# Moving the operand-splitting steps of the next z chunk to other places in the mixing loop

### What is the reference?

```python
def _moe2_ref(x, w_theta, w_tok_r, w_tok_i, w_ch):
    theta = x @ w_theta
    cos_t, sin_t = (np.cos(theta), np.sin(theta))
    zr = x * cos_t
    zi = x * sin_t
    yr = np.einsum('ts,bsd->btd', w_tok_r, zr)   # w_tok_r: 4224 x 4224
    yi = np.einsum('ts,bsd->btd', w_tok_i, zi)
    y = yr + yi
    u = x + y
    return (u + np.maximum(u @ w_ch, 0.0)).astype(np.float32)
```

### Which lines change?

The places of the seven z steps are changed: from product 6 of pair 1, products 4, 5, 6 of pair 2 and of pair 3, to product 5 of pair 1 and products 1, 3, 5 of pairs 2 and 3. At a place, the z step now stands behind the weight step on both engines; before, it stood ahead of it. ScalarE's z step loses its own wait for the product before. The steps, their number and their order among themselves stay.

```diff
-        ZPLACE = {1: {6: 0}, 2: {4: 1, 5: 2, 6: 3}, 3: {4: 4, 5: 5, 6: 6}}
+        ZPLACE = {1: {5: 0}, 2: {1: 1, 3: 2, 5: 3}, 3: {1: 4, 3: 5, 5: 6}}
...
                 for i in range(STEPS):
                     add_r(c, p, i4, i)
-                    if not last and i in ZPLACE.get(i4, ()):
-                        low_z(3 * (c + 1) + jj, par, jj, ZPLACE[i4][i])
                     if last and i4 == 3 and i > 4:
                         low_left(c, i)
                     elif last and i4 == 3:
                         low_next(c, i)
                     else:
                         low_w(c, p + 1, i, (i4 + 1) % 2)
+                    if not last and i in ZPLACE.get(i4, ()):
+                        low_z(3 * (c + 1) + jj, par, jj, ZPLACE[i4][i])
...
                 for i in range(STEPS):
-                    if not last and i in ZPLACE.get(i4, ()):
-                        act.wait_ge(mm_done, mixed(c, pair(jj, i4), i - 1))
-                        high_z(3 * (c + 1) + jj, par, jj, ZPLACE[i4][i])
                     if last and i4 == 3 and i > 4:
                         left_w(c, i)
                     else:
                         next_w(c, jj, i4, i)
+                    if not last and i in ZPLACE.get(i4, ()):
+                        high_z(3 * (c + 1) + jj, par, jj, ZPLACE[i4][i])
```

### Where does the old version spend its time?

One profiled execution on the slowest core, in us unless ns is written; L12 is line 12 of the kernel. 1 busy time (PEld: TensorE's weight loads), 2 busy tenths in 40 slices (PEclk: granted clock), 3 DMA queues, 4 the chain that ended last, 5 costly groups with the idle time before them and its releaser, 6 DMA issues.

```text
span 3152.7 us, 58578 instructions
## 1 busy us (share of the span) xinstructions
PE 3040.4 (96%) x17542; PEld 2872.5 (91%) x17542; DVE 2450.2 (78%) x4263; ACT 1323.0 (42%) x2474; POOL 1629.9 (52%) x1536
## 2 busy tenths in 40 slices
PE   6888889999999899999999999999999999999999
PEld 4666569999898899999999999999999999999999
DVE  8888667777778787878778787887878787787776
ACT  2222346666666343334334343433433343333443
POOL 7887026667666554545445453545545454543221
PEclk9999999999999899999999999999999999999999
DMA  7775742323323666666666565665656666665442
GB/s 248 272 271 200 266 144 101 126 102 111 116 101 121 225 227 218 230 225 220 228 223 228 207 242 198 229 237 212 234 204 231 224 230 220 224 225 173 137 148 68
DMA packets 213453, 618.35 MB, mean 196 GB/s; under 512 B 20289, under 2 KB 61505, under 8 KB 211201
## 3 DMA queue, kind: packets, MB, share of 16 engines
q1 hardware_dynamic: 203600, 603.19, 53.9%
q10 hardware_dynamic: 9696, 13.37, 1.5%
HBM read 399.82 MB, written 216.66 MB: 196 GB/s over the span
## 4 chain that ended last, share of the span: by engine, by line
PE 85%; POOLq 6%; issue 3%; DVE 2%; POOL 1%; DMA 1%; ACT 1%; SPq 1%; DVEq 0%; ACTq 0%
PE banks L1661 62%; PE banks L1489 11%; POOLq L1080 6%; PE banks L1599 4%; PE banks L1601 2%; PE banks L1585 2%; POOL head L1078 1%; PE banks L1740 1%; PE banks L1575 1%; PE banks L1577 1%; DMA m_scr<-mst 1%; DVE zl L835 0%; DVE hl L810 0%; DVE wl L830 0%; DVE angle L823 0%
## 5 line engine op out<-in xcount | busy, mean ns | idle before, releaser
L1661 PE MATMUL banks<-zh,wh 128*128 128x384 f32 x3828 | 1288.4, 337 | 16.5 <-DVE rbuf L887 16.5
L1661 PE MATMUL banks<-zh,wl 128*128 128x384 f32 x3828 | 1281.6, 335 | 0.0
L1661 PE MATMUL banks<-zl,wh 128*128 128x384 f32 x3828 | 1281.0, 335 | 0.0
L887 DVE TENSOR_TENSOR rbuf<-rbuf,banks 128x384 f32<-128x384 f32 x1168 | 645.7, 553 | 293.1 <-PE banks L1661 252.6
L1661 PEld LDWEIGHTS banks<-zh,wh 128*128 128x128 f32 x3828 | 720.3, 188 | 19.9 <-issue 6.9
L1661 PEld LDWEIGHTS banks<-zl,wh 128*128 128x128 f32 x3828 | 720.5, 188 | 0.0
L1661 PEld LDWEIGHTS banks<-zh,wl 128*128 128x128 f32 x3828 | 720.0, 188 | 0.0
L1113 POOL TENSOR_TENSOR wsum<-wraw 128x384 f32<-128x384 f32 x176 | 179.3, 1019 | 1033.6 <-DVE wl L830 908.1
L1304 ACT ACTIVATE wh<-wsum 128x384 fp32r<-128x384 f32 x704 | 370.3, 526 | 726.3 <-PE banks L1661 699.1
L1304 ACT ACTIVATE wh<-wraw 128x384 fp32r<-128x384 f32 x528 | 278.6, 528 | 497.4 <-PE banks L1661 497.4
L830 DVE TENSOR_TENSOR wl<-wsum,wh 128x384 fp32r<-128x384 f32 x664 | 449.1, 677 | 46.1 <-ACT wh L1304 20.0
(11 more groups left out here) (147 smaller groups left out, 4272.3 us busy)
## 6 DMA issues: line engine op xcount, KB each, us to landing
wraw<-w_pairs SPq DMA_DIRECT2D x176, 768.0 KB, 6.7
rbuf<-y_scr SPq DMA_DIRECT2D x176, 768.0 KB, 5.7
y_scr<-rbuf SPq DMA_DIRECT2D x160, 768.0 KB, 4.0
xin<-x_pad SPq DMA_DIRECT2D x22, 1728.0 KB, 8.3
z_scr<-zsc SPq DMA_DIRECT2D x33, 768.0 KB, 4.0
zraw<-z_scr SPq DMA_DIRECT2D x33, 768.0 KB, 7.3
x_scr<-x1s SPq DMA_DIRECT2D x22, 576.0 KB, 3.0
t_scr<-tst ACTq DMA_DIRECT2D x44, 288.0 KB, 4.3
```

The costliest lines, as they stand in the source:

```text
L887: dve.tensor_tensor(part, part, dst(k, i), ALU.add).then_inc(r_done, 1)
L1661: last = pe.matmul(dst, l[w][:, q, :], r[par][:, operand, q, :], start=starts and q == 0 and t == 0, stop=q == 2 and t == 2, skip_group_ch ...
```

### What were the times without the change?

| | |
|---|---|
| median of 3 runs | 3154.63 us (3154.46 to 3158.31) |
| the profiled execution's own time | 3154.46 us |
| its span | 3152.7 us |
| TensorE (PE) busy | 3040.4 us, 96% |
| VectorE (DVE) busy | 2450.2 us, 78% |
| ScalarE (ACT) busy | 1323.0 us, 42% |
| GpSimd (POOL) busy | 1629.9 us, 52% |
| granted TensorE clock, mean | 0.988 |
| the chain that ended last | 62% in the matmuls of line 1661 |

### What did the forecast say?

The prediction took TensorE's unbroken matmuls to bound the mixing stage; 60 places x 0.35 us = 21 us of new waits, added to 3154.6, gave about 3175 us, range 3153 to 3196.

### What happened to the run time?

Change in run time: +1.4%.

The changed kernel takes 3199.03 us (median of 4 runs, 3197.74 to 3200.37), the kernel before 3154.55 us beside it: 44.5 us more, ratio 1.0139, 95% interval 1.0121 to 1.0156. The profiled execution has a span of 3198.9 us; the mean granted clock is 0.988 as before, so the clock has no part in it.

The account below looks back on a forecast made before the run.

Parts of the forecast that it names:

- nothing could be gained: Mixing stage: TensorE's matmuls run 359.3 us unbroken and the change removes no work; faster was given 0.03.
- the race after the weight subtraction: Product 1, pairs three and four: GpSimd's waiting sum goes ahead of VectorE's z subtraction and ends at 1845.12.
- The rival outcome: VectorE's back-to-back subtractions keep GpSimd waiting; addition 2 starts 0.1 us late, within slack; about 3155 us; within 0.2% 0.39.
- the harm: Addition of product 2 ends about 1846.15; product 4 wants it about 1845.85, so TensorE waits an estimated 0.3 us.
- ScalarE's copies: Copies belonging to the 210 z subtractions, moved along with them; the prediction gave no time for them.
- 60 places: Two such places in each of 30 passes, 0.35 us each: 21 us, giving about 3175 us.
- the reversed case: GpSimd's sum starts before VectorE's weight subtraction at product 1; TensorE loses up to 1 us.
- the common case: VectorE's weight subtraction of product 1 starts before GpSimd's sum; TensorE loses an estimated 0.3 us.
- the prediction's own prices: TensorE's loss per place: an estimated 0.3 us, and up to 1 us where the order is reversed.

### Why was the prediction right in its mechanism and too small in its size?

The main cause of the 44.5 us: in each of 30 passes (a pass is four pairs, 0 to 3, of seven products), two z subtractions of VectorE were put behind the weight subtraction of product 1, one in pair 2 and one in pair 3, where GpSimd is summing weights. The two engines exclude each other there, so a z subtraction takes 1.37 us instead of 0.55, the addition of product 2 comes late, and TensorE, which ran without a stop in these stretches before, waits before product 4. As read from the trace it loses 0.54 us in pair 2 and 0.92 us in pair 3 of each pass. With GpSimd's sums cut to 8 of 128 columns and all else as changed, the kernel took 3152.9 us, no longer than before.

- *That nothing could be gained, since TensorE runs without a break.* Right: no kernel tried was measurably faster than before.
- *That in the race after the weight subtraction the waiting sum of GpSimd goes ahead of the next VectorE subtraction.* Right: at product 1 of pair 2 the sum went first, and the z subtraction took 1.37 us. The rival outcome, VectorE keeping GpSimd waiting and the time staying at 3155 us, did not come.
- *That the harm is in the addition of product 2 and the wait before product 4.* Right: with the same steps one product later, at product 2, the z subtraction of pair 2 was still held (1.36 us), now ahead of the addition of product 3, and the kernel took 3154.8 us. (That of pair 3 was no longer held there, so the proof is pair 2.)
- *That ScalarE's copies, moved too, do not matter.* The prediction gave them no price; with the copies left as changed and GpSimd's sums cut short nothing was lost, so this holds.
- *That each of 60 places costs about 0.35 us, 21 us in sum and 3175 us.* This is the step that failed; the measured 3199 us lies just outside the range of 3153 to 3196. In the trace the place in pair 2 costs 0.54 us and the one in pair 3 0.92 us. With only the place in pair 2 kept, the kernel took 17.6 us more than before, with only that in pair 3 29.9 us more.

Why pair 3 costs so much more than estimated: the prediction took the case where VectorE's weight subtraction starts first (0.3 us) as the common one, and the reversed case ("up to 1 us") as the exception. In pair 3 of the kernel before that was true, in 23 of the 27 passes looked at, though narrowly: the two started within 0.07 us of each other. But the change itself turned it round. GpSimd starts its sums when the weight subtraction of product 6 is done. Before, a z subtraction stood ahead of it, and the first sum began 0.02 us after addition 0 started (1852.36 and 1852.34); with the z step gone from product 6 it begins 0.37 us before (1270.26 and 1270.63). The third sum is then ahead of the weight subtraction of product 1 in 27 of 27 passes, and that subtraction (1.20 us) and the z subtraction behind it (1.36 us) are both held. The size of the reversed case was right; how often it comes was not. With it in every pass in pair 3, and the common case in pair 2, the prediction's own prices give 30 x 0.3 + 30 x 1 = 39 us. The prediction used the phase of the other engine from the trace before, though the change moved it. This is read from the traces; no run gave back the z step of product 6 alone.

In pair 2 the excess over 0.3 us has two smaller causes. The first is of the same kind, with the opposite sign: the z step of pair 1, now at product 5, falls into GpSimd's z sums and takes 1.31 us (1257.23), so the weight subtraction of product 6 is late, and GpSimd starts its weight sums 0.37 us after addition 0 was due (1259.54 and 1259.17) instead of 0.02. Its second sum is then still running when the weight subtraction of product 1 begins; the subtraction takes 0.83 us, and the third sum ends 1.70 us after the subtraction began, where the prediction had 1.43. Addition 2 ends about 0.12 us later than reckoned. The second is the restart: the second matmul after a stop comes 0.28 us after the first instead of 0.17, 0.11 us at each stop that the prediction did not have. Together they make 0.23 of the 0.24 us. That this is the excess is read from the trace and was not tried alone.

The order of the two subtractions matters as well. With the new places but the z step ahead of the weight step the kernel took 3169.1 us, 14 us more than before: in pair 3 the z subtraction got through in 0.55 us, one operation was held instead of two, and TensorE did not stop there. With the old places and the new order it took 3159.3 us, 4 us more; there it is the z subtraction of product 6 of pair 1 that is held, by the first weight sum, in 12 of 27 passes.

On the exclusion the Trainium skill, SBUF — State Buffer, section "Who interferes with whom", says that a VectorE instruction with two SBUF inputs contends with a GpSimd instruction that reads SBUF, that the port pair which the two share is an exclusive lock, and that the order of issue decides who is blocked. The trace agrees: subtractions of two SBUF tiles grew from 0.55 to 1.37 us, while additions that read one of their inputs from PSUM stayed at 0.54 us beside a running sum (the addition at 1260.90, the sum from 1260.72 to 1261.85).

### What carries over to other kernels?

Before moving an operation on an engine with spare time, look at what the other engines do at the new place, and at which result the bottleneck waits for next: here the same held subtraction in pair 2 cost 0.5 us at one product and nothing one product later. And do not read the phase of a neighbouring engine from the old trace alone; ask whether the move also changes when that engine starts, above all where two starts lie within 0.1 us of each other. Where two engines exclude each other, two exposed operations in a row can each be held by another operation.

### What did the runs show of the hardware?

When VectorE and GpSimd both had work queued, they took turns by instruction: with two VectorE subtractions in a row and a GpSimd sum waiting, the sum ran between them (the sum recorded at 1261.82 for 1.32 us, the z subtraction at 1262.19 for 1.37 us). In pair 2 this happened in all 27 passes looked at. The turns go the other way too: the w subtraction at 1261.44 was held by GpSimd's second sum and then ran ahead of the third. The held time is counted as busy in the profile: VectorE's busy time from 1200 to 2850 us rose from 1309.33 to 1362.09 us in the changed kernel although it did less there (2217 instructions against 2270).

After a stop TensorE's first matmul started 0.06 us after the end of the addition that it waited for (1264.02 and 1264.08), and the next followed 0.28 us later instead of 0.17.
